# An attention and two feed-forward stages on one core: order of work at the tile ends, GpSimd's weight sums paced by steps, one load moved behind the ring

## The chip, the core and the metric

The kernel runs on 1 core of one Trainium2 chip. The metric is the device time of one execution in microseconds (us). A core has five engines: TensorE (PE: matmuls; its weight loads are PEld), VectorE (DVE), ScalarE (ACT), GpSimd (POOL) and SyncE (SP), which here issues most DMAs. The engines run side by side and wait for each other by semaphores.

## The reference

Three stages follow each other, all in float32:

```python
k_p, v_p = mean of 8 neighbouring rows of k, v          # q, k, v: (8, 8, 576, 64)
attn = softmax(q @ k_p.T / 8);  x = attn @ v_p          # x: 4608 tokens x 512
h = x @ w_in;  g = maximum(0.01 * h, h);  y = g @ w_out # w_in 512x2048
out = (((y @ w1) * (y @ w2)) @ w3) @ w_out2             # w1, w2 512x1024, w3 1024x1024
```

`(h @ w3) @ w_out2` is computed as `h @ (w3 @ w_out2)`.

## The kernel before

Each float32 operand of a large matmul is split into a high part (fp32r) and a low part, what is left of it. A product is three matmuls: high x high, high x low, low x high (`high_low`, L593 to L601). So each operand needs an instruction for its high part (a copy, on ScalarE) and one for its low part (a subtract, on VectorE for activations, on GpSimd for weights).

**Start.** Up to about 117 us w3 is transposed and multiplied with w_out2 (`fold`), and the first five pairs of heads go through attention. The result, `w3_w_out_scratch`, lies in DRAM.

**First half.** The 4608 tokens are nine tiles of 512. A tile has STEPS = 16 steps, one for each 128 columns of the hidden layer. `first(s)` (L690) is 12 matmuls that make h of step s in one of two banks of PSUM; `second(s)` (L706) is 12 matmuls that add g of step s to the four sums of the tile (banks 0 to 3). TensorE's order in a tile (L817 to L831) is, for f = 0 to 15: first of step f + 1, then second of step f. At f = 15 the first() is already the next tile's. `second` has four column blocks m of three matmuls each; it waits for both parts of g.

Between first and second ScalarE and VectorE turn h into g (`step` L887, `leaky` L1142):
- ScalarE copies 0.01 h to SBUF (`a_copied`); VectorE takes the maximum with h in place (L1145, `g_ready`);
- ScalarE copies the high part (`high_of_g`, `g_high`); VectorE subtracts it (L1140, `low_of_g`, `g_low`).

At f = 14 the next tile's x is split too: `high_of_tile` (ScalarE, four copies) and `low_of_tile` (VectorE, four subtracts, L1152); both stand ahead of the copy and the maximum of that step. first() at f = 15 waits for each of the four parts before its three matmuls. After the last step `copy_sums` takes banks 0 and 2 (ScalarE) and 1 and 3 (VectorE, L1165) out to `io`, behind that step's `low_of_g`; SP stores them as y.

**Attention beside it.** In tiles 0 to 5 and the first 12 steps of tile 6 one pair of heads takes four steps (j = f % 4) of attention: at j = 0 six query transposes and one of the keys (`qk`, L614, L616) ahead of first(), the scores (L627) between first() and second(); at j = 3 the values' product (`pv`, L655) between them. VectorE has at j = 0 the copy of the queries (L1067), the values' sum (L1061), and after `leaky` maximum and subtract over the scores (L1074, L1077); at j = 1 `normalize` (L1086 to L1093) and after `leaky` six of nine transposes of the probabilities (L1114, `turn_probs(n, 0)`); at j = 2 the other three (`turn_probs(n, 1)`) ahead of `leaky`, and behind it the keys' sum (L1052); at j = 3 the copy of x (L1121) ahead of `leaky`. `qk` of the next pair waits for that copy, `pv` for the transposes.

**GpSimd** first splits the weights w_in and w_out into their sixteen slots. Then it runs 16 times `prep(n)` (L330): four sums and differences of 128x128 blocks of w1 and w2, one cast of 896 columns (L345), one subtract (L347), one store; each is followed by the three DMA issues that load the data of two preps later. Eight `split_wf(f)` follow (L352): load 128 rows of w3 @ w_out2, cast, subtract, store. Before the change all 24 follow each other as fast as their data allow. The only other work of GpSimd comes with the second half (`sum_y`).

**Second half.** From about 1001 us the tokens go through the second network in five pairs of token blocks (BLOCKS, 512 and four times 448 columns) with a Strassen-like scheme: for each of eight groups of a pair, seven `block` products (L722, matmuls L750) of six matmuls instead of eight; after four groups (a half) `rows` (L754, matmuls L771) multiplies with w3 @ w_out2. Each group needs two loads of 896 KB (`load_ring`, into one of RING = 5 buffers), each half four loads of 512 KB (`load_wf`). Block 0 of group g waits for ring loads 2g and 2g + 1.

**SP's order at the change.** SP issues in program order, and a wait holds all that is behind it. During the last tile: y of the first pair, ring loads 0 to 4, and after the last step `load_wf(0)`, `store_tile` (four stores of 256 KB), a wait until these are stored. In the loop (L570 to L585) each group issues two ring loads once the seventh block of its group is done, and at the first group of each later half `load_wf`.

Of the kernel before, what the change touches and what calls it, by code (L numbers as in the profile page):

```python
# [40 lines left out]
LEAK = 0.01  # L41
# [5 lines left out]
def build(nc, q, k, v, w_in, w_out1, w1, w2, w3, w_out2, out):  # L47
# [6 lines left out]
    KT = DM // P  # L54
    STEPS = FF // P
# [37 lines left out]
    with ExitStack() as ctx:  # L93
# [203 lines left out]
        def rows_before(half):  # L297
            return sum(h < half for h, _ in ROW_BLOCKS)
# [11 lines left out]
        def _(pool):  # L310
# [19 lines left out]
            def prep(n):  # L330

                f, j, buf = n // 2, n % 2, raw[:, n % 2, :, :].rearrange("p a (c m) -> p (a c) m", m=P)
                a21, a11, a12, a22, s1, s2, s3, s4 = (buf[:, i, :] for i in range(8))
                pool.wait_ge(prep_in[j], 3 * DMA * (f + 1))
                pool.tensor_tensor(s1, a21, a22, ALU.add).then_inc(prep_sum, 1)
                pool.tensor_tensor(s3, a11, a21, ALU.subtract).then_inc(prep_sum, 1)
                pool.wait_ge(prep_sum, 4 * n + 1)
                pool.tensor_tensor(s2, s1, a11, ALU.subtract).then_inc(prep_sum, 1)
                pool.wait_ge(prep_sum, 4 * n + 3)
                pool.tensor_tensor(s4, a12, s2, ALU.subtract).then_inc(prep_sum, 1)  # L340
                seven = buf[:, 1:8, :].rearrange("p c m -> p (c m)")
                if n:
                    pool.wait_ge(prep_stored, DMA * n)
                pool.wait_ge(prep_sum, 4 * n + 4)
                pool.tensor_copy(staged[:, 0, :], seven).then_inc(prep_high, 1)  # L345
                pool.wait_ge(prep_high, n + 1)
                pool.tensor_tensor(staged[:, 1, :], seven, staged[:, 0, :], ALU.subtract).then_inc(prep_low, 1)  # L347
                pool.wait_ge(prep_low, n + 1)
                pool.dma_start(wc_dram[f, j], staged.bitcast(F32).rearrange("p r n -> p (r n)")
                               ).then_inc(prep_stored, DMA)  # L350
# [63 lines left out]
            for half in range(2):  # L414
                split(half, STEPS - 2 + half, STEPS - 2 + half)
                load_prep(half)
            for n in range(2 * STEPS2):
                prep(n)
                if n + 2 < 2 * STEPS2:
                    load_prep(n + 2)  # L420
            for e in (0, 1):
                pool.wait_ge(fold_stored[e], DMA * F2 // P // 2)
            for f in range(STEPS2):
                split_wf(f)
            for pair in range(len(BLOCKS)):
                sum_y(pair)
# [3 lines left out]
        def _(sp):  # L430
# [116 lines left out]
            def load_wf(half):  # L547
                for f in range(4):
                    sp.dma_start(wf[:, f].bitcast(F32), wfs_dram[half % 2 * 4 + f]).then_inc(wf_in, DMA)
# [13 lines left out]
            for n in range(RING):  # L563
                sp.wait_ge(g_used, last + 10 + n)
                load_ring(n)
            sp.wait_ge(g_used, last + STEPS)
            load_wf(0)
            store_tile(TILES - 1, y_rows(TILES - 1))
            sp.wait_ge(io_stored, BASE + 4 * DMA * TILES)
            for pair in range(len(BLOCKS)):  # L570
                for half in range(2):
                    for f in range(4):
                        group = STEPS2 * pair + 4 * half + f
                        sp.wait_ge(block_done, made(group, 6))
                        for n in (2 * group + RING, 2 * group + RING + 1):
                            if n < 2 * GROUPS:
                                load_ring(n)
                        if f == 0 and 2 * pair + half > 0:
                            sp.wait_ge(rows_done, rows_before(2 * pair + half))
                            load_wf(half)  # L580
                    if half == 0 and pair + 1 < len(BLOCKS):
                        sp.wait_ge(y_low, 7 * (pair + 1))
                        load_y(pair + 1)
                    if half == 1:
                        store_rows(2 * pair + 1)  # L585
# [7 lines left out]
        def _(pe):  # L593
# [109 lines left out]
                                    ps[:, FIRST + slot % 2, :], kt == 0, kt == KT - 1)  # L703
                last.then_inc(first_done, 1)

            def second(s, slot, tile):  # L706

                pe.wait_ge(g_high, s + 1)
                pe.wait_ge(g_low, s + (BASE + 1))
                for m in range(KT):  # L710
                    if slot == 0 and m < 2:

                        pe.wait_ge((out_act, out_dve)[m], 2 * tile + BASE)
                    cols = slice(m * P, (m + 1) * P)
                    last = high_low([(slots[:, slot, 1, 0, cols], slots[:, slot, 1, 1, cols],
                                      g_h[:, slot % 2, :], g_l[:, slot % 2, :])],
                                    ps[:, m, :], slot == 0, slot == STEPS - 1)
                    if slot == STEPS - 1 and m < KT - 1:
                        last.then_inc(sum_done, 1)
                last.then_inc(g_used, 1)  # L720
# [96 lines left out]
            def tile(t, pairs, after):  # L817
                for f in range(STEPS):
                    s = STEPS * t + f
                    n = PAIRS * t + (EARLY + f // 4)  # L820
                    attend = f // 4 < pairs
                    stages = {"qk": lambda: qk(n), "scores": lambda: scores(n), "pv": lambda: pv(n)}
                    if attend and f % 4 in BEFORE:
                        stages[BEFORE[f % 4]]()
                    if f + 1 < STEPS:
                        first(s + 1, f + 1, None)
                    else:
                        after()
                    if attend and f % 4 in BETWEEN:
                        stages[BETWEEN[f % 4]]()  # L830
                    second(s, f, t)  # L831

            with pe.Fori(0, TILES - 3) as t:
                tile(t, PAIRS, lambda: first(STEPS * t + STEPS, 0, t + 1))
# [12 lines left out]
        def _(act):  # L847
# [3 lines left out]
            def copy(dst, src, scale=1.0):  # L851
                return act.activation(dst, src, ACT.Copy, scale=scale)  # L852
# [28 lines left out]
            def high_of_g(s, b):  # L881
                act.wait_ge(g_ready, s + (BASE + 1))
                if not (isinstance(s, int) and s < 2):
                    act.wait_ge(g_used, s + (BASE - 1))
                copy(g_h[:, b, :], g[:, b, :]).then_inc(g_high, 1)

            def step(s, b, scale):  # L887


                act.wait_ge(first_done, s + 1)  # L890
                if not (isinstance(s, int) and s < 2):
                    act.wait_ge(g_low, s + (BASE - 1))
                copy(g[:, b, :], ps[:, FIRST + b, :], scale).then_inc(a_copied, 1)
                high_of_g(s, b)

            def high_of_tile(tile, steps):
# [45 lines left out]
            def tile(t, pairs):  # L942
                for f in range(STEPS):
                    s = STEPS * t + f
                    n = PAIRS * t + (EARLY + f // 4)
                    j, attend = f % 4, f // 4 < pairs
                    if attend and j == 0:
                        copy_qk(n)
                    if attend and j == 1:
                        exp(n)  # L950
                    if f == STEPS - 2:
                        high_of_tile(t + 1, s + 2)
                    if attend and j == 3:
                        copy_x(n)
                    step(s + 1, (f + 1) % 2, LEAK)
                copy_sums(t, True)

            last = BASE + (TILES - 1) * STEPS
# [80 lines left out]
        def _(dve):  # L1039
# [99 lines left out]
                    dve.wait_ge(g_used, s + (BASE - 1))  # L1139
                dve.tensor_tensor(g_l[:, b, :], g[:, b, :], g_h[:, b, :], ALU.subtract).then_inc(g_low, 1)  # L1140

            def leaky(s, b):  # L1142

                dve.wait_ge(a_copied, s + 1)
                dve.tensor_tensor(g[:, b, :], g[:, b, :], ps[:, FIRST + b, :], ALU.max).then_inc(g_ready, 1)  # L1145
                low_of_g(s, b)

            def low_of_tile(tile, steps):
# [43 lines left out]
            def tile(t, pairs):  # L1192
                for f in range(STEPS):
                    s = STEPS * t + f
                    n = PAIRS * t + (EARLY + f // 4)
                    j, attend = f % 4, f // 4 < pairs
                    if attend and j == 0:
                        copy_q(n)
                        pool_values(n)
                    if attend and j == 1:  # L1200
                        normalize(n)
                    if f == STEPS - 2:
                        low_of_tile(t + 1, s + 2)
                    if attend and j == 2:
                        turn_probs(n, 1)
                    if attend and j == 3:
                        copy_x(n)
                    leaky(s + 1, (f + 1) % 2)
                    if attend and j == 0:
                        shift(n)  # L1210
                    if attend and j == 1:
                        turn_probs(n, 0)
                    if attend and j == 2 and (f // 4 < pairs - 1 or pairs == PAIRS):
                        pool_keys(n + 1)
                copy_sums(t, STEPS * t + STEPS, True)

            def low_of_y(pair, i):
                size, m = BLOCKS[pair], MOVING[i]
# [84 lines left out]
```

## Time and profile before

| | us |
|---|---|
| median of 3 timed runs | 1549.99 |
| lowest and highest | 1547.82, 1559.25 |
| the profiled execution | 1560.52 |
| its span, first to last instruction | 1558.5 |
| TensorE busy with matmuls | 1517.3 |
| VectorE busy | 928.7 |
| ScalarE busy | 445.1 |
| GpSimd busy | 277.5 |

The profile is one execution of the kernel and has its own time. Its timeline merges neighbouring instructions of one kind: start, length, engine, line, shapes and their count, and in brackets for how long the engine had been idle before and what ended that. A matmul is shown somewhat longer than it holds TensorE, since the next one starts ahead of its end: 12 matmuls of one first() or second() are shown with 3.0 us and follow each other at 2.76. The mean granted TensorE clock is 0.991 of full speed.

### The profile page before, as it was taken

How to read it: one execution, taken by the hardware profiler on the slowest of the kernel's cores; microseconds unless marked ns; L12 is line 12 of the kernel's file. 1: busy time of each engine (PE TensorE's matmuls, PEld its weight loads, DVE VectorE, ACT ScalarE, POOL GpSimd, SP SyncE). 2: the span in 40 equal slices, each digit the busy share in tenths (PEclk: the TensorE clock that was granted, in tenths of full speed). 3: DMA queues.
4: the chain of work that ended last, by engine and by line, in shares of the span. 5: the costliest groups of instructions: out<-in, count | busy, mean ns of one | idle time of the engine just before them, and what ended most of it. 6: DMA issues, size and time to landing. Idle time of an engine off the chain costs nothing.

```text
span 1558.5 us, 20641 instructions
## 1 busy us (share of the span) xinstructions
PE 1517.3 (97%) x7564; PEld 1247.3 (80%) x7564; DVE 928.7 (60%) x1351; ACT 445.1 (29%) x780; POOL 277.5 (18%) x286
## 2 busy tenths in 40 slices
PE   7999989999999999999999999999999999999999
PEld 5677867878787778787878888878898888888987
DVE  6778888887887878778863233442542533525423
ACT  3322222322322323223223232322232322323221
POOL 5859788330000000000000002002002001020000
PEclk9999999999999999999999999999999999999999
DMA  7754654542222312222211010454565475556532
GB/s 220 212 147 131 208 195 167 191 139 53 65 80 55 89 42 76 66 52 92 54 42 55 1 53 29 158 202 179 188 228 217 149 283 196 197 188 263 209 125 109
DMA packets 101532, 210.56 MB, mean 135 GB/s; under 512 B 45152, under 2 KB 49248, under 8 KB 101472
## 3 DMA queue, kind: packets, MB, share of 16 engines
q1 hardware_dynamic: 93024, 176.18, 33.5%
q0 software_dynamic: 8448, 33.56, 6.3%
q8 instruction: 39, 0.64, 0.2%
q14 instruction: 21, 0.17, 0.0%
HBM read 161.48 MB, written 48.23 MB: 135 GB/s over the span
## 4 chain that ended last, share of the span: by engine, by line
PE 84%; DVE 10%; issue 4%; ACT 2%; DMA 1%; SPq 0%; DVEq 0%; ACTq 0%
PE ps L599 43%; PE ps L750 23%; PE ps L771 13%; DVE att L1114 2%; PE ps L655 2%; PE ps L627 1%; DVE g L1145 1%; ACT fr L852 1%; DVE fr L1152 1%; PE ps L614 1%; DVE att L1077 1%; DVE att L1086 1%; ACT att L862 1%; DVE att L1074 1%; DVE fr L1140 1%
## 5 line engine op out<-in xcount | busy, mean ns | idle before, releaser
L599 PE MATMUL ps<-fr 128*128 128x512 f32 x3648 | 872.4, 396 | 17.9 <-DVE fr L1140 9.0
L599 PEld LDWEIGHTS ps<-fr 128*128 128x128 f32 x3648 | 682.5, 190 | 178.8 <-issue 20.6
L750 PE MATMUL ps<-fr 128*128 128x448 f32 (+1 forms) x1680 | 354.7, 371 | 3.8 <-issue 3.8
L750 PEld LDWEIGHTS ps<-fr 128*128 128x128 f32 x1680 | 316.3, 189 | 39.6 <-issue 5.3
L771 PE MATMUL ps<-fr 128*128 128x512 f32 x864 | 199.4, 389 | 0.0
L376 POOL TENSOR_TENSOR att<-fr 128x896 f32<-128x896 f32 (+1 forms) x5 | 10.9, 2173 | 1016.7 <-DMA fr<-y_scratch 1016.7
L771 PEld LDWEIGHTS ps<-fr 128*128 128x128 f32 x864 | 162.2, 188 | 33.2
L1140 DVE TENSOR_TENSOR fr<-g,fr 128x512 fp32r<-128x512 f32 x144 | 114.3, 794 | 101.0 <-ACT fr L852 101.0
L1145 DVE TENSOR_TENSOR g<-g,ps 128x512 f32<-128x512 f32 x144 | 98.5, 684 | 119.7 <-ACT g L852 118.4
L852 ACT ACTIVATE fr<-g 128x512 fp32r<-128x512 f32 x144 | 91.0, 632 | 248.8 <-DVE g L1145 246.7
L852 ACT ACTIVATE att<-ps 128x448 f32<-128x448 f32 (+3 forms) x222 | 98.9, 461 | 217.3 <-PE ps L750 135.7
L852 ACT ACTIVATE g<-ps 128x512 f32<-128x512 f32 x152 | 90.5, 595 | 242.6 <-PE ps L599 242.5
L1114 DVE STREAM_TRANSPOSE att<-att 32x384 f32<-32x384 f32 x243 | 137.8, 567 | 3.4
L852 ACT ACTIVATE fr<-att 128x448 fp32r<-128x448 f32 (+3 forms) x100 | 65.5, 663 | 180.0 <-DVE att L1247 133.9
L1242 DVE TENSOR_TENSOR att<-att,ps 128x448 f32<-128x448 f32 (+1 forms) x40 | 25.4, 635 | 103.2 <-PE ps L750 103.2
L1230 DVE TENSOR_TENSOR fr<-att,fr 128x448 fp32r<-128x448 f32 (+1 forms) x80 | 51.1, 639 | 52.4 <-ACT fr L852 52.4
L1239 DVE TENSOR_TENSOR att<-att,ps 128x448 f32<-128x448 f32 (+1 forms) x40 | 25.2, 630 | 94.6 <-PE ps L750 94.6
L1061 DVE TENSOR_REDUCE att<-att 72x128 f32<-72x1024 f32 x32 | 63.0, 1969 | 3.8 <-DMA att<-in_v 3.8
L1052 DVE TENSOR_REDUCE att<-att 72x128 f32<-72x1024 f32 x32 | 62.5, 1953 | 2.9 <-DMA att<-in_k 2.9
L862 ACT ACTIVATE att<-att 96x864 f32<-96x864 f32 x32 | 29.6, 926 | 95.9 <-DVE att L1077 95.9
L1086 DVE TENSOR_REDUCE att<-att 96x12 f32<-96x864 f32 x32 | 33.5, 1048 | 29.8 <-ACT att L862 29.8
L627 PEld LDWEIGHTS ps<-att 64*96 64x96 f32 x768 | 36.1, 165 | 12.0 <-issue 10.5
(71 smaller groups left out, 877.2 us busy)
## 6 DMA issues: line engine op xcount, KB each, us to landing
fr<-w_w_sums_scratch SPq DMA_DIRECT2D x80, 896.0 KB, 6.3
fr<-w_w_out_split_scratch SPq DMA_DIRECT2D x40, 512.0 KB, 8.4
w_w_sums_scratch<-fr POOLq DMA_DIRECT2D x16, 896.0 KB, 4.1
att<-in_k SPq DMA_DIRECT2D x32, 288.0 KB
att<-in_q SPq DMA_DIRECT2D x64, 144.0 KB, 3.8
att<-in_v SPq DMA_DIRECT2D x32, 288.0 KB
y_scratch<-io SPq DMA_DIRECT2D x36, 256.0 KB, 2.3
io<-x_scratch SPq DMA_DIRECT2D x8, 1024.0 KB, 5.3
```

Of the source, the lines that this page charges most:

```text
L599: last = pe.matmul(dst, s_, m_, start=start and j == 0 and e == 0, stop=stop and j == len(terms) - 1 and e == 2)
L627: last = pe.matmul(ps[0:ROWS, SECOND + h, u * SP:(u + 1) * SP], q_t[dims, u * ROWS:(u + 1) * ROWS], k_t[dims, :], start=True, stop=True)
L750: done = pe.matmul(dst, st, mv, start=i < 3 and j == 0 and e == 0, stop=j == 1 and e == 2, skip_group_check=True)
L771: done = pe.matmul(ps[:, n % 4, :], st, mv, start=f == 0 and e == 0, stop=f == 3 and e == 2, skip_group_check=True)
L852: return act.activation(dst, src, ACT.Copy, scale=scale)
L1052: dve.tensor_reduce(k_sum[:, :].rearrange("p (h d) -> p h d", h=2), raw_k[:, :, :].rearrange("p h (j d) -> p h d j", d=D), AX_X, ALU.add). ...
L1061: dve.tensor_reduce(v_sum[:, :, :], raw_v[:, :, :].rearrange("p h (j d) -> p h d j", d=D), AX_X, ALU.add).then_inc(values_pooled, 1)
L1086: dve.tensor_reduce(row_sum[:, :], probs[:, :, :, 0:SP].rearrange("p h u c -> p (h u) c"), AX_X, ALU.add).then_inc(sum_ready, 1)
L1114: last = dve.transpose(dst[keys, :, rows], src[rows, :, keys])
L1140: dve.tensor_tensor(g_l[:, b, :], g[:, b, :], g_h[:, b, :], ALU.subtract).then_inc(g_low, 1)
L1145: dve.tensor_tensor(g[:, b, :], g[:, b, :], ps[:, FIRST + b, :], ALU.max).then_inc(g_ready, 1)
L1230: dve.tensor_tensor(low, sums[:, (n % 2, 2 + n % 2)[t], 0:size], high, ALU.subtract).then_inc(prod_low, 1)
```

## The change

Five edits:
- At f = 14 the copy (ScalarE) and the maximum (VectorE) of step 15 stand ahead of the high and low parts of the next x, and the high and low parts of g(15) behind them.
- At f = 14 the last three transposes of the probabilities stand behind `leaky`, not ahead of it; the values' product at f = 15 stands between the second and the third column block of second(15), not ahead of it.
- At f = 15 VectorE copies its two sums out between the maximum and the low part of the next tile's first g; ScalarE's order there is as before.
- GpSimd waits for `first_done` ahead of every prep and every split. With `first_done` counting first() of all steps, prep 0 to 2 wait for 6, 8 and 10 of them, the others for 16 x tile + 2, 4, 6, 8 or 10 in tiles 1, 2 and 3 (three in the last); the splits for 2, 4, 6 and 8 in tiles 4 and 5.
- SP issues `load_wf(0)` in the loop, behind the first group's two ring loads, instead of ahead of `store_tile`. Its own wait for the last step goes.

```diff
             for n in range(2 * STEPS2):
+                tile, place = (0, n + 2) if n < 3 else divmod(n + 2, 5)
+                pool.wait_ge(first_done, STEPS * tile + 2 * place + 2)
                 prep(n)
...
             for f in range(STEPS2):
+                pool.wait_ge(first_done, STEPS * (4 + f // 4) + 2 * (f % 4) + 2)
                 split_wf(f)
...
-            sp.wait_ge(g_used, last + STEPS)
-            load_wf(0)
             store_tile(TILES - 1, y_rows(TILES - 1))
...
-                        if f == 0 and 2 * pair + half > 0:
-                            sp.wait_ge(rows_done, rows_before(2 * pair + half))
+                        if f == 0:
+                            if 2 * pair + half > 0:
+                                sp.wait_ge(rows_done, rows_before(2 * pair + half))
                             load_wf(half)
...
-            def second(s, slot, tile):
+            def second(s, slot, tile, between=None):
...
+                    if between and m == KT // 2:
+                        between()
                     cols = slice(m * P, (m + 1) * P)
...
-                    if attend and f % 4 in BETWEEN:
-                        stages[BETWEEN[f % 4]]()
-                    second(s, f, t)
+                    between = stages[BETWEEN[f % 4]] if attend and f % 4 in BETWEEN else None
+                    if between and f + 1 < STEPS:
+                        between()
+                    second(s, f, t, between if f + 1 == STEPS else None)
...
-            def step(s, b, scale):
+            def step(s, b, scale, between=None):
...
                 copy(g[:, b, :], ps[:, FIRST + b, :], scale).then_inc(a_copied, 1)
+                if between:
+                    between()
                 high_of_g(s, b)
...
-                    if f == STEPS - 2:
-                        high_of_tile(t + 1, s + 2)
                     if attend and j == 3:
                         copy_x(n)
-                    step(s + 1, (f + 1) % 2, LEAK)
+                    step(s + 1, (f + 1) % 2, LEAK, (lambda: high_of_tile(t + 1, s + 2)) if f == STEPS - 2 else None)
...
-            def leaky(s, b):
+            def leaky(s, b, between=None):
...
                 dve.tensor_tensor(g[:, b, :], g[:, b, :], ps[:, FIRST + b, :], ALU.max).then_inc(g_ready, 1)
+                if between:
+                    between()
                 low_of_g(s, b)
...
-                    if f == STEPS - 2:
-                        low_of_tile(t + 1, s + 2)
-                    if attend and j == 2:
+                    if attend and j == 2 and f < STEPS - 2:
                         turn_probs(n, 1)
                     if attend and j == 3:
                         copy_x(n)
-                    leaky(s + 1, (f + 1) % 2)
+                    between = {STEPS - 2: lambda: low_of_tile(t + 1, s + 2),
+                               STEPS - 1: lambda: copy_sums(t, STEPS * t + STEPS, True)}
+                    leaky(s + 1, (f + 1) % 2, between.get(f))
+                    if attend and f == STEPS - 2:
+                        turn_probs(n, 1)
...
-                copy_sums(t, STEPS * t + STEPS, True)
```

## Rows read from the trace of the kernel before

**Rows 1.** The page: shares of the chain that ended last, by engine.
```profile
PE 84%; DVE 10%; issue 4%; ACT 2%; DMA 1%; SPq 0%; DVEq 0%; ACTq 0%
```

**Rows 2.** Timeline (start us, length us, engine, line), TensorE: query transposes of some pairs.
```profile
180.75 0.66 PE L614 MATMUL ps<-ident,att 96*128 96x96 f32 x6
...
214.90 0.84 PE L614 MATMUL ps<-ident,att 96*128 96x96 f32 x6
...
268.28 0.66 PE L614 MATMUL ps<-ident,att 96*128 96x96 f32 x6
...
293.47 0.66 PE L614 MATMUL ps<-ident,att 96*128 96x96 f32 x6
...
324.41 0.70 PE L614 MATMUL ps<-ident,att 96*128 96x96 f32 x6
...
734.68 0.66 PE L614 MATMUL ps<-ident,att 96*128 96x96 f32 x6
```

**Rows 3.** Timeline, all engines: the end of tile 3, GpSimd idle.
```profile
506.77 16.62 PE L599 MATMUL ps<-fr 128*128 128x512 f32 x72
...
518.04 2.20 ACT L852 ACTIVATE fr<-io 128x512 fp32r<-128x512 f32 x4 [2.71 <-PE ps L599]
519.47 2.50 DVE L1152 TENSOR_TENSOR fr<-io,fr 128x512 fp32r<-128x512 f32 x4
...
522.00 1.74 DVE L1114 STREAM_TRANSPOSE att<-att 32x384 f32<-32x384 f32 x3
...
523.79 1.19 PE L655 MATMUL ps<-att 72*64 72x288 f32 x8 [0.40 <-DVE att L1114]
...
525.75 1.97 DVE L1052 TENSOR_REDUCE att<-att 72x128 f32<-72x1024 f32 x1
...
525.89 3.02 PE L599 MATMUL ps<-fr 128*128 128x512 f32 x12 [0.92 <-DVE fr L1140]
527.64 0.44 DVE L1121 TENSOR_SCALAR att<-ps 128x288 f32<-128x288 f32 x1
```

**Rows 4.** Timeline, all engines: the end of tile 0, GpSimd at a prep.
```profile
199.62 5.96 DVE L1152 TENSOR_TENSOR fr<-io,fr 128x512 fp32r<-128x512 f32 x4
...
201.34 1.20 POOL L345 CAST fr<-raw 128x896 fp32r<-128x896 f32 x1
...
203.23 0.93 PE L599 MATMUL ps<-fr 128*128 128x512 f32 x3 [0.40 <-DVE fr L1152]
...
209.61 5.49 PE L599 MATMUL ps<-fr 128*128 128x512 f32 x12 [1.00 <-DVE fr L1140]
```

**Rows 5.** Timeline, all engines: inside tile 1, steps 2 to 4, GpSimd at preps.
```profile
254.92 2.12 POOL L347 TENSOR_TENSOR fr<-raw,fr 128x896 fp32r<-128x896 f32 x1
255.32 2.27 DVE L1140 TENSOR_TENSOR fr<-g,fr 128x512 fp32r<-128x512 f32 x1 [0.70 <-ACT fr L852]
...
259.73 0.47 POOL L335 TENSOR_TENSOR raw<-raw 128x128 f32<-128x128 f32 x1
...
261.71 0.93 POOL L345 CAST fr<-raw 128x896 fp32r<-128x896 f32 x1
262.72 2.10 POOL L347 TENSOR_TENSOR fr<-raw,fr 128x896 fp32r<-128x896 f32 x1
...
265.42 3.03 PE L599 MATMUL ps<-fr 128*128 128x512 f32 x12 [0.93 <-DVE fr L1140]
```

**Rows 6.** Timeline, TensorE: second(15) at the end of tile 4.
```profile
628.04 4.60 PE L599 MATMUL ps<-fr 128*128 128x512 f32 x12 [0.92 <-DVE fr L1140]
```

**Rows 7.** Timelines of SP's queue and of TensorE, second half.
```profile
1006.84 1.74 SPq L549 DMA_DIRECT2D fr<-w_w_out_split_scratch  x4
...
1019.66 29.78 SPq L544 DMA_DIRECT2D fr<-w_w_sums_scratch  x8
...
1024.35 20.87 PE L750 MATMUL ps<-fr 128*128 128x512 f32 x84 [2.58 <-issue]
...
1259.96 8.75 PE L750 MATMUL ps<-fr 128*128 128x448 f32 x42 [0.72 <-issue]
```

## The prediction

> **What bounds the kernel now.** I read the chain of work that ended last first: 84% of it is TensorE, 10% VectorE, 4% issue [rows 1]. So only what makes TensorE stand still, or run slow, can be won, and I looked for those moments in TensorE's timeline. In the nine token tiles of the first half the first query transpose of every fourth step (L614) is a clock mark. Inside a tile two marks are 293.47 - 268.28 = 25.19 us apart, with TensorE full; a tile of sixteen steps would take 4 x 25.19 = 100.76 us. Measured against that [rows 2]:
> - over the end of tile 0: 214.90 - 180.75 = 34.15, 8.96 us lost;
> - inside tile 1: 293.47 - 214.90 = 78.57, against 3 x 25.19 3.00 lost;
> - over its end: 324.41 - 293.47 = 30.94, 5.75 lost;
> - tiles 2 to 5: 734.68 - 324.41 = 410.27, 7.23 lost: four ends at 1.4 and one clock drop of 1.6, below.
>
> That is 24.94 us. After 735 us no tile has attention at its end, and the waits of that stretch list none of TensorE's up to the second half.
>
> **What a tile end costs, without GpSimd** [rows 3]. GpSimd has nothing to do at the end of tile 3. The 72 matmuls that begin at 506.77 are second(12), first(14), second(13), first(15), second(14), first(16), each 12 x 0.23 = 2.76 us, so first(15) is done at 517.80 and first(16) at 523.32. From 518.04 ScalarE takes the four high parts of the next x (2.20 us), VectorE from 519.47 the four low parts (2.50), then the last transposes of the probabilities (522.00, 1.74), and only then the maximum of step 15. The values' product (L655) waits for the transposes until 523.79; second(15) waits for the low part of that maximum until 525.89. Idle 0.40 + 0.92, and with the switches between the kinds of matmul about the 1.4 of above.
>
> **What GpSimd adds.** At the end of tile 0 the same four low parts take 5.96 instead of 2.50 us, because GpSimd's cast and subtract for the weight sums (L345, L347) lie in the same stretch; TensorE stops between the parts of first(16), and second(15), at 209.61, takes 5.49 us for 12 matmuls instead of 3.02, so it ran at the lower clock level after those stops [rows 4]. Inside tile 1 a subtract that began at 254.92 stretched VectorE's low part of g to 2.27 us (a low part of x, of the same shape, takes 0.63 in quiet), and second(3) was 0.93 late at 265.42 [rows 5]. The 3.0 us inside tile 1 are of this kind.
>
> **The change, part by part.**
>
> *Maximum ahead of the low parts, transposes behind.* No instruction is added. At the end of an attended tile I lay the durations of [rows 3] in the new order. An instruction of 512 columns counts 0.6 to 0.7. ScalarE: copy of step 15 517.95 to 518.5, highs at 0.55 each until 520.75, high of g(15) until 521.4. VectorE: the long transposes end at 519.43 as before; maximum until 520.1, four lows at 0.625 each until 522.65 (the first 520.8), low of g(15) until 523.3, last transposes until 525.0. TensorE: second(14) ends at 520.56; first(16) starts at 520.8 instead, 0.26 late, since the first low comes one maximum later; it ends at 523.6, when g(15)'s low part is 0.3 us old. So second(15) starts at once.
>
> *Values' product in the middle of second(15).* Its first two column blocks take 1.38 us, until 524.97; the product is then ready but for 0.05. It takes 1.15, the other two blocks 1.38: second(15) ends at 527.6 against 525.89 + 2.76 = 528.65 before. Left at each end: 0.26 + 0.05 + some 0.1 for one more switch = 0.4, saved 1.0. What is late next: VectorE then has the keys' sum (1.97) and the copy of x_pair (0.44), until 527.4, and the next query transposes wait for that copy; they start at 527.6. This cover is 0.2 us thin. If it is gone, the end costs what the copy is late, bounds 0 to 1; I take 0, since both times follow from the same rows.
>
> *Sums copied out ahead of g(16)'s low part.* Two copies of 0.6 to 0.7 go in front of it. In the layout above it ends at 530.2; second(16) wants it after the query transposes, first(17) and the scores, at 532.4. 2.2 us of cover, so nothing; on ScalarE only the four highs stand differently, and the next query copy is done at 530.6 for scores at 531.2. The ends of tiles 6 and 7 have no attention and no idle time now; in the new order the first low part is 2.1 us after first(15), the maximum's low 4.6, wanted at 2.72 and 5.44: 0.
>
> *GpSimd paced.* Each of 16 preps now waits until first() of an odd step 1, 3, 5, 7 or 9 is done (tile 0 from step 5), each wf split for one of steps 1, 3, 5, 7 of tiles 4 and 5. Behind the waiting instruction GpSimd has only its own later preps and splits and their DMAs; SP wants their results at the last tile, some 400 us after the last now ends. So no tile end has GpSimd in it any more: tile 0's end costs 0.4 instead of 8.96, and the clock drop goes with its stops (tile 4's second(15) took 4.60 us [rows 6], behind the same small stops as tile 3's, so part of this is chance). In the steps themselves, an undisturbed prep has its cast 2.0 us after its first sum and its subtract 3.0 to 5.1 after [rows 5]. VectorE's low part of g is due 2.1 us after first(), so it can meet the cast: at most 0.93 late. Wanted only 6.7 after. The delay runs on through the softmax to the next low part, ready at 11.4 and wanted at 12.2. In the other kind of step (after the nine transposes) low of g is due at 4.8 to 5.5 and the subtract ends at 5.1: it waits 0.3 us of 0.8. So 0 by this layout. Bounds: below, 0 as in the marks of tile 0; above, 0.93 as at 265.42 for each of 16 preps, 15 us. I take 0.5 in all, for the layout gives covers in each case. The splits have half a prep's columns and hit the same places: within the same 0.5.
>
> Here a rule speaks against pacing alone. The Trainium skill (SBUF — State Buffer, Who interferes with whom) says that a VectorE instruction with two SBUF inputs and a GpSimd instruction that reads SBUF exclude each other for the whole instruction, whichever began first, while a VectorE reduction never does. By it a low part that meets cast and subtract in a row could be kept out of both; that result is the second rival below.
>
> *w3@w_out's load behind the ring.* SP now issues four 512 KB loads of wf at 1006.84, then four 256 KB stores of y, and waits for the stores; the loads of ring 5 and 6 go out at 1019.66. TensorE stands until 1024.35, 2.58 us, which is ring 5's landing 4.7 us after its issue [rows 7]. With wf behind, 3.1 MB in 12.8 us becomes 1 MB in some 4.3, so the stores are down by about 1012. Then SP waits for eight blocks of the product; five more of 6 x 0.227 = 1.36 us stand between them and the stop at 1021.77, so that is 1015.0. Ring 5 lands at 1019.7: the 2.58 go. wf is wanted at 1024.35 + 20.87 = 1045.2, less the stop, and lands by some 1031. Behind it ring 7, issued at 1024.3, is wanted 6.8 later. The later halves already have this order (two ring loads, four of wf, then a ring load one group later), and wait for it 0 to 0.72 [rows 7]. I take 0.3: saved 2.3, bounds 1.9 to 2.6.
>
> **Sum.** Lost now 24.94 + 2.58 = 27.5. Left: six ends at 0.4 = 2.4, inside the tiles 0.5, ring 0.3: 3.2. Saved 24.3. The profiled execution took 1560.52 (span 1558.5 and 2.0 around it), so it would be 1536.2. The median of the three timed runs, 1549.99, is 10.5 less; nothing shows what these runs lacked. Clock drops (2.5 twice, 1.6) are the part that may differ from run to run. I take the whole saving off the median: 1549.99 - 24.3 = 1526, rounded.
>
> **Rivals.**
> 1. *The ends gain less than laid out* (the copy of x_pair late, or the product waiting; the two clock drops absent in the timed runs already). For it: covers of 0.05 to 0.3 us, and 10.5 us between profile and median. Against: each duration is one the trace repeats at tiles 2, 3, 5. Six ends at 0 instead of 1.0 and 5 of clock: 24.3 - 11 = 13; 1537.
> 2. *The low part of g is kept out by cast and subtract together.* It would be done 5.8 after first() and the softmax behind it pushes the next low to 13.8, wanted at 12.2: 1.6 for each of ten preps in such steps, 16 us; 24.3 - 16 = 8; 1542. Against: at the end of tile 0 the third low part got in between the cast (until 202.54) and the subtract: TensorE went on at 203.23 [rows 4].
> 3. *Slower:* each collision also drops the clock. A late second() then costs 0.93 and the 2.47 of 5.49 - 3.02, 3.4 us, at 16 preps 54: 24.3 - 54 gives 1580. It decides from 1.5 us per prep. Against: the stops of 0.9 inside tile 1 were followed by 12 matmuls in 3.03, at full clock [rows 5].
> 4. *The waits don't pace*: GpSimd falls behind so that preps reach the tile ends. From first sum to the end of its subtract a prep needs 5.1 us [rows 5] of the 12.6 that it has; only its load could do it. Gain of the order alone, 6 + 2.3: 1542.
>
> **Chances.** Forecast 0.72; first rival 0.14; second and fourth 0.11; third 0.03. The range takes in rivals 1 and 2 in part and 9 us below, for runs that hold more clock drops than the profile: 1517 to 1541. About 1% (15.5 us) is what a measurement of this kernel can tell from no change; faster than 1534.5 needs a gain of two thirds of the sum: 0.8. Within 1%: 0.17. Slower by more: 0.03.
>
> **What would show it.** Right: marks of L614 some 101.2 us apart in all six tiles, no second() of 12 matmuls above 3.1 us, L1152 at 2.50 in every tile, L655 directly between two halves of second(15), GpSimd's rows in sixteen groups that end before step 11, and at most 0.3 idle before L750 near 1022. Wrong: idle before L599 by L1140 at the paced steps, an L1140 of over 1.7 us, query transposes that wait for L1121, or ring idle moved to the next group at over 1 us.

## The result, and the profile after

| | before | after |
|---|---|---|
| median | 1548.88 (6 runs) | 1533.33 (6 runs) |
| lowest and highest | 1546.46, 1559.25 | 1531.79, 1537.02 |
| ratio | | 0.9905, 95% interval 0.9882 to 0.9928 |
| span of the profiled execution | 1558.5 | 1531.3 |

The change saves 15.5 us in the medians. The forecast was 1526, a saving of 24.3, so the kernel is faster as forecast, but by two thirds of what was forecast. The two profiled executions lie 27.2 us apart. Both numbers have to be explained.

Chain shares by engine, the page of the changed kernel (against [rows 1]):

```profile
PE 87%; DVE 7%; issue 2%; ACT 2%; DMA 1%; POOL 0%; SPq 0%; DVEq 0%; ACTq 0%
```

TensorE's timeline, changed kernel: query transposes (now L616) at the marks of [rows 2]:

```profile
181.64 0.66 PE L616 MATMUL ps<-ident,att 96*128 96x96 f32 x6
...
207.33 0.66 PE L616 MATMUL ps<-ident,att 96*128 96x96 f32 x6
...
282.90 0.66 PE L616 MATMUL ps<-ident,att 96*128 96x96 f32 x6
...
308.55 0.66 PE L616 MATMUL ps<-ident,att 96*128 96x96 f32 x6
```

Over the end of tile 0 the marks are 25.69 us apart, over that of tile 1 25.65, and inside tile 1 (207.33 to 282.90) three times 25.19. An end costs 0.5 where it cost 8.96 and 5.75.

The end of tile 3 in the changed kernel, all engines, same place as [rows 3]:

```profile
501.18 0.60 ACT L857 ACTIVATE g<-ps 128x512 f32<-128x512 f32 x1 [2.66 <-PE ps L601]
501.68 2.18 ACT L857 ACTIVATE fr<-io 128x512 fp32r<-128x512 f32 x4
502.65 0.69 DVE L1150 TENSOR_TENSOR g<-g,ps 128x512 f32<-128x512 f32 x1
503.26 2.49 DVE L1159 TENSOR_TENSOR fr<-io,fr 128x512 fp32r<-128x512 f32 x4
...
504.09 4.38 PE L601 MATMUL ps<-fr 128*128 128x512 f32 x18 [0.23 <-DVE fr L1159]
505.67 0.68 DVE L1145 TENSOR_TENSOR fr<-g,fr 128x512 fp32r<-128x512 f32 x1
506.38 1.74 DVE L1119 STREAM_TRANSPOSE att<-att 32x384 f32<-32x384 f32 x3
508.15 1.94 DVE L1057 TENSOR_REDUCE att<-att 72x128 f32<-72x1024 f32 x1
...
508.40 1.19 PE L657 MATMUL ps<-att 72*64 72x288 f32 x8
```

These rows agree with the layout of the prediction. First(16) is 0.23 late by the first low part (L1159; 0.26 was said). Its 12 matmuls and the first six of second(15) are one piece of 18: second(15) does not wait. The product (L657) follows at once; the transposes (L1119) ended 0.28 before. The low parts take 2.49 us at each of the six ends. GpSimd stands idle across the ends where it ran before; its timeline around the end of tile 0:

```profile
210.95 0.45 POOL L335 TENSOR_TENSOR raw<-raw 128x128 f32<-128x128 f32 x1 [42.60 <-PE ps L601]
```

Second half, TensorE, against [rows 7]: the stop of 2.58 us is gone, the first half of the first pair is one piece of 150 matmuls, and the page has 0.2 us of idle time ahead of L754 in all:

```profile
985.08 34.46 PE L754 MATMUL ps<-fr 128*128 128x512 f32 x150
```

### The profile page after: what moved, and what is told of

Its sections match the earlier page's. It is cut to its first block, busy times and chain, and to the rows that moved or that the text cites. A ratio compares the mean times of both kernels' runs of the same rounds, so it can differ in the third digit from the quotient of the medians.

```text
span 1531.3 us, 20664 instructions
## 1 busy us (share of the span) xinstructions
PE 1505.3 (98%) x7564; PEld 1241.8 (81%) x7564; DVE 920.2 (60%) x1351; ACT 442.9 (29%) x780; POOL 275.0 (18%) x286
## 4 chain that ended last, share of the span: by engine, by line
PE 87%; DVE 7%; issue 2%; ACT 2%; DMA 1%; POOL 0%; SPq 0%; DVEq 0%; ACTq 0%
PE ps L601 46%; PE ps L754 23%; PE ps L775 13%; PE ps L657 2%; PE ps L629 2%; DVE att L1119 1%; PE ps L616 1%; ACT fr L857 1%; DVE g L1150 1%; DVE att L1082 1%; DVE att L1091 1%; DVE att L1066 1%; DVE att L1079 1%; ACT att L867 1%; DMA att<-in_v 1%
## 5 line engine op out<-in xcount | busy, mean ns | idle before, releaser
L601 PEld LDWEIGHTS ps<-fr 128*128 128x128 f32 x3648 | 678.0, 188 | 165.0 <-issue 14.3
L754 PE MATMUL ps<-fr 128*128 128x448 f32 (+1 forms) x1680 | 352.7, 370 | 0.2
L754 PEld LDWEIGHTS ps<-fr 128*128 128x128 f32 x1680 | 315.2, 188 | 35.2 <-issue 1.2
L775 PE MATMUL ps<-fr 128*128 128x512 f32 x864 | 199.4, 389 | 0.0
L1145 DVE TENSOR_TENSOR fr<-g,fr 128x512 fp32r<-128x512 f32 x144 | 108.9, 756 | 89.9 <-ACT fr L857 89.9
L1119 DVE STREAM_TRANSPOSE att<-att 32x384 f32<-32x384 f32 x243 | 137.9, 567 | 3.4
L376 POOL TENSOR_TENSOR att<-fr 128x896 f32<-128x896 f32 (+1 forms) x5 | 10.8, 2170 | 669.4 <-DMA fr<-y_scratch 669.4
L629 PEld LDWEIGHTS ps<-att 64*96 64x96 f32 x768 | 36.0, 165 | 12.0 <-issue 10.5
```

The costliest lines, as they stand in the source:

```text
L601: last = pe.matmul(dst, s_, m_, start=start and j == 0 and e == 0, stop=stop and j == len(terms) - 1 and e == 2)
L629: last = pe.matmul(ps[0:ROWS, SECOND + h, u * SP:(u + 1) * SP], q_t[dims, u * ROWS:(u + 1) * ROWS], k_t[dims, :], start=True, stop=True)
L754: done = pe.matmul(dst, st, mv, start=i < 3 and j == 0 and e == 0, stop=j == 1 and e == 2, skip_group_check=True)
L775: done = pe.matmul(ps[:, n % 4, :], st, mv, start=f == 0 and e == 0, stop=f == 3 and e == 2, skip_group_check=True)
L1119: last = dve.transpose(dst[keys, :, rows], src[rows, :, keys])
```

## The experiments

The table gives, from the profile of each kernel, what is lost against 25.19 us per mark: at the ends of tiles 0 to 5, and in all between the first and the last mark. The first mark counted is that of step 4 of tile 0 (130.38 us in the profile shown), the last that of step 0 of tile 6 (734.68). "Timed" is the median. Each group of runs had its own runs of the kernel before, with medians 1548.89, 1548.25 and 1547.99.

| kernel | ends of tiles 0, 1, 2, 3, 4, 5 | all | timed | ratio, 95% interval |
|---|---|---|---|---|
| before (the profile shown) | 9.0, 5.8, 1.4, 1.4, 3.0, 1.4 | 24.9 | | |
| base_a | 4.5, 5.1, 1.4, 1.4, 1.4, 1.4 | 17.9 | 1549.15 | 0.9996 (0.9967 to 1.0025) |
| base_b | 3.8, 3.1, 1.4, 1.4, 1.4, 1.4 | 16.1 | one run | |
| ring_only | 6.5, 1.4, 1.4, 1.4, 1.4, 1.4 | 14.3 | 1547.57 | 0.9977 (0.9951 to 1.0003) |
| pace_only | 3.0, 1.4, 1.4, 1.4, 1.4, 1.4 | 10.3 | 1542.84 | 0.9961 (0.9936 to 0.9987) |
| order_only | 2.3, 2.8, 0.5, 0.5, 0.5, 0.5 | 7.8 | 1537.71 | 0.9927 (0.9904 to 0.9949) |
| no_pace | 4.2, 2.6, 0.5, 0.5, 0.5, 0.5 | 10.8 | 1538.10 | 0.9933 (0.9906 to 0.9960) |
| no_max | 1.0, 1.1, 1.1, 1.1, 1.1, 1.1 | 6.8 | 1536.79 | 0.9929 (0.9902 to 0.9956) |
| no_split | 1.7, 1.6, 1.6, 1.6, 1.7, 1.6 | 10.2 | 1538.72 | 0.9942 (0.9921 to 0.9962) |
| late_old | 6.2, 4.4, 5.9, 1.4, 1.4, 1.4 | 20.6 | 1551.76 | 1.0018 (1.0001 to 1.0035) |
| late_new | 5.9, 3.1, 4.6, 0.5, 0.5, 0.5 | 15.0 | 1544.58 | 0.9967 (0.9951 to 0.9984) |
| no_ring | 0.5, 0.5, 0.5, 0.5, 0.5, 0.5 | 3.3 | 1534.51 | 0.9898 (0.9875 to 0.9922) |
| after_a | 0.5, 0.5, 0.5, 0.5, 0.5, 0.5 | 3.3 | 1532.86 | 0.9904 (0.9876 to 0.9932) |

### Was the profile of before an ordinary execution?

base_a and base_b are the kernel before, unchanged; after_a is the changed kernel again.

> The kernel before, unchanged. Theory one (chance): the profiled execution of before lost more at the ends of tiles 0 and 1 and by clock drops than an ordinary one; a new profile comes with another span, nearer 1546, and with other losses between the L614 marks at 180.75, 214.90, 293.47 and 324.41. Theory two (the profiling itself lengthens this kernel): the new profile is near 1558 again with the same 8.96 and 5.75 us at these ends, while the timed runs stay at 1547 to 1550.

> The kernel before, a third profile. Two profiles so far lost 24.9 and 17.9 us between the first and the last L614 mark; ends of tiles 2, 3 and 5 were 1.40 to 1.45 in both. If chance in GpSimd's free run is the cause: tiles 2, 3, 5 again at 1.4, the ends of tiles 0 and 1 at yet other values between 1.4 and 9. If the first profile was an outlier of one kind only: about 18 again.

> The changed kernel again, for its spread. If the loss before was the part that varies and the change took it away: profile again with six ends at 0.46 to 0.51, 3 to 4 us lost between the first and the last L614 mark (before: 24.9 and 17.9 in two profiles), median 1532 to 1534. If the after profile was a lucky one: losses of 8 us or more.

It was not. Tiles 2, 3 and 5 repeat to 0.05 us, but the ends of tiles 0 and 1, where GpSimd runs free, come out differently each time. Timeline of base_b, all engines, the end of tile 0, against [rows 4]:

```profile
181.61 0.66 PE L614 MATMUL ps<-ident,att 96*128 96x96 f32 x6
...
199.36 2.09 POOL L347 TENSOR_TENSOR fr<-raw,fr 128x896 fp32r<-128x896 f32 x1
...
199.90 3.90 DVE L1152 TENSOR_TENSOR fr<-io,fr 128x512 fp32r<-128x512 f32 x4
...
202.14 2.99 PE L599 MATMUL ps<-fr 128*128 128x512 f32 x12 [2.02 <-DVE fr L1152]
...
210.59 0.66 PE L614 MATMUL ps<-ident,att 96*128 96x96 f32 x6
```

Here the subtract began 0.54 us ahead of the first low part and held only that one up: four lows in 3.90 us, not 5.96, and no lower clock behind it. The marks are 28.98 apart, 3.8 lost instead of 8.96. Theory one (chance) holds. Theory two (the profiling itself lengthens the kernel by the same amount each time) falls: base_b's profiled execution took 1550.27, and the runs of before on the same chip 1545.39 to 1554.83. A smaller share of it stays open. In all six profiles with a free running GpSimd the profiled execution lay above the median, by 2.3 to 11.6 us; in the eight with a paced GpSimd it lay between 2.3 below and 2.5 above.

In the four profiles with the first half of before (these two, the one shown, ring_only) the loss is 24.9, 17.9, 16.1 and 14.3; without the one shown the mean is 16.1. More than half of what the one shown has more is lower clock. Its second(15) took 5.49 us twice (granted clock 0.50) and 4.60 once (0.63 in that stretch) against 3.02, 6.5 us in all. The three others have one such second(15) each, at the end of tile 1 in base_a and base_b and of tile 0 in ring_only (4.61), worth 1.4 to 1.6 us. TensorE, base_a and then base_b:

```profile
315.80 4.39 PE L599 MATMUL ps<-fr 128*128 128x512 f32 x12 [0.92 <-DVE fr L1140]
...
312.81 4.62 PE L599 MATMUL ps<-fr 128*128 128x512 f32 x12 [0.92 <-DVE fr L1140]
```

So 5.0 of the 8.8 us between 24.9 and 16.1 are clock. The other 3.8 are stops and stretched low parts: without the clock the ends of tiles 0 and 1 were 6.5 and 3.3 in the one shown, against 4.5 and 3.7 in base_a, 3.8 and 1.5 in base_b. The changed kernel repeats its 3.3. The timed runs say the same: 73 of before, in three groups, lie between 1542.2 and 1565.9 us, the twelve of the changed kernel between 1531.8 and 1537.0.

### Each part alone

pace_only, ring_only and order_only put one part of the diff into the kernel before: the two `pool.wait_ge(first_done, ...)` lines; `load_wf(0)` behind the ring; all edits of ScalarE, VectorE and TensorE.

> GpSimd's waits alone. If the sum of my prediction holds for timed runs: tile 0's and 1's ends fall from 8.96 and 5.75 to the quiet 1.4 and the 3.0 inside tile 1 go, 14.9 us less, near 1534. If the timed runs of before lack the 10.5 us that lie between their median and the profile just there: 3 to 6 us less, near 1544. Its profile: all six ends near 1.4 in either case, span near 1543.

> load_wf(0) behind the ring alone: 2.3 us less (1546.5); the idle of 2.58 before L750 near 1022 gone and no new one over 0.3. Rival: the wait moves to the next group and nothing is saved (1549).

> The order at the tile ends alone (maximum, transposes, product, sums), GpSimd free running. Quiet ends 0.5 instead of 1.4, four of them 3.7 us; at tiles 0 and 1 the low parts still meet GpSimd, so 1 to 3 us there. Near 1543. If orders matter only once GpSimd is paced: 1545 to 1546.

Pacing alone brings all ends to the quiet 1.4 but for the first, with the same stops and a lower clock behind them (TensorE, pace_only):

```profile
202.82 1.19 PE L658 MATMUL ps<-att 72*64 72x288 f32 x8 [0.39 <-DVE att L1117]
204.93 4.61 PE L602 MATMUL ps<-fr 128*128 128x512 f32 x12 [0.92 <-DVE fr L1143]
```

Its timed saving, 6.0 us, is what was expected if ordinary runs lack what the profile has more. Order alone saves 11.2, twice the 6 that was expected and three times what the quiet ends explain (4 x 0.9 = 3.7). Against the 16.1 of before its profile loses 4.6 less at and around the ends of tiles 0 and 1, and has 0.6 less behind the last mark. That makes 8.9; where the other 2.3 of the timed saving sit is not shown. The ring alone takes the stop away in its profile and saves 1.3 us in the medians, with 1 inside the interval: that is not told from nothing.

### Each part taken out

```diff
# no_pace
-                pool.wait_ge(first_done, STEPS * tile + 2 * place + 2)
-                pool.wait_ge(first_done, STEPS * (4 + f // 4) + 2 * (f % 4) + 2)
# no_max: both tile splits back ahead of step() and leaky() at f = STEPS - 2
+                    if f == STEPS - 2:
+                        low_of_tile(t + 1, s + 2)
# no_split
-                    if between and f + 1 < STEPS:
+                    if between:
                         between()
-                    second(s, f, t, between if f + 1 == STEPS else None)
+                    second(s, f, t)
# no_ring: load_wf(0) back ahead of store_tile, with its wait
```

> The change without GpSimd's waits. Order alone gave 0.9927 and the ring alone 0.9977. If the effects add: 0.9904, so the waits add nothing beyond what the order has taken; if the waits still take what order alone left at the ends of tiles 0 and 1 (2.3 and 2.8 us in its profile, of which 1.8 and 2.3 are GpSimd's): 3 to 4 us above after_a, ratio 0.993.

> The change with the high and low parts of the next x back ahead of the copy and the maximum of step 15; transposes still behind, product still in the middle. By my layout the maximum then ends at 522.7, the low part of g(15) near 524.1 and the transposes near 525.9, so at each end second(15) is 0.7 us late and the product waits another 0.4: ends at 1.4 to 1.7 instead of 0.5, some 6 us in all, near 1539. If the maximum's place is worth nothing: 1533.

> The change with the product back ahead of second(15). It then waits for the transposes (ready 1.4 us after first(16) in my layout): each end 1.9 instead of 0.5, six ends 8.4 us, near 1541. If the product's place is worth nothing: 1533.

> The change with load_wf(0) back ahead of the stores of y. The stops before L750 in that place were 2.58, 1.98, 1.12 and 2.09 us in four profiles: 1 to 2.6 us above the changed kernel, near 1535. If the move is worth nothing: 1533.

On one chip: 1532.86 with all parts, 1538.10 without the pacing (5.2 more, where 3 to 4 were expected; 7.5 in the profiles), 1536.79 without the maximum's place (3.9), 1538.72 without the product's (5.9). The last two lose 0.6 and 1.15 us per end in the profile, the same in all six to 0.05: 3.5 and 6.9. Both were expected dearer (6 and 8.4). No_max also loses 0.6 between the last mark and the second half. Where the time sits is plain in no_split's timeline of TensorE:

```profile
504.86 2.97 PE L601 MATMUL ps<-fr 128*128 128x512 f32 x12 [0.23 <-DVE fr L1159]
508.95 1.19 PE L657 MATMUL ps<-att 72*64 72x288 f32 x8 [1.11 <-DVE att L1119]
510.07 3.02 PE L601 MATMUL ps<-fr 128*128 128x512 f32 x12
```

The product waits 1.11 us for transposes that now stand behind everything. So this edit is not a gain of its own: it pays for the transposes' new place. For the ring, medians 1534.51 (no_ring) and 1532.86 (after_a) point to 1.65 us, but the ratios (0.9898 and 0.9904, on different chips) point the other way. The stop is gone in the profile; its worth in time stays open.

### GpSimd put onto the tile ends on purpose

late_old is pace_only, late_new the changed kernel, each with:

```diff
-                pool.wait_ge(first_done, STEPS * tile + 2 * place + 2)
+                pool.wait_ge(first_done, STEPS * tile + 2 * place + 8)
```

> The order of before, GpSimd's preps held back by three more steps (wait for 6 more first()), so that the fifth prep of tiles 0, 1 and 2 starts when first(15) is done. If a prep beside the low parts of the next x is what made the ends dear: these three ends cost 4 to 9 us instead of 1.4 to 3.0 in pace_only, in the same way in all three, the others 1.4; 10 to 20 us above pace_only, near 1557. If not: as pace_only, 1543.

> The same late preps in the changed kernel. If order and pacing are independent: the same 10 to 20 us on top of 1533. If the new order also makes an end less sensitive (order alone lost 2.3 and 2.8 us where before lost 4.5 to 9.0 and 5.1 to 5.8): the three ends at 2 to 3.5 instead of 0.5, 1539 to 1542.

The ends of tiles 0, 1 and 2, where the fifth prep now begins with first(15) done, cost 6.2, 4.4, 5.9 and 5.9, 3.1, 4.6; those of tiles 3 to 5 stay at 1.4 and 0.5. (The wait for six more first() is six steps later, some 38 us, not three as the expectation of late_old says.) The same work, moved to another place, makes a paced kernel that is no faster than before. This is the cause shown by itself. Timed, late_old is 8.9 us over pace_only and late_new 11.7 over after_a; the chips differ, and by the ratios it is 8.8 and 9.8. That is just under the 10 to 20 expected. The second half of the expectation for late_new falls: the new order is no less sensitive (12.1 us above its quiet ends, the old one 12.2). Some 4 us of either are matmuls that ran at a lower clock behind the stops. The timeline of late_new, all engines, at the end of tile 0:

```profile
197.82 0.93 POOL L345 CAST fr<-raw 128x896 fp32r<-128x896 f32 x1
197.95 5.04 DVE L1159 TENSOR_TENSOR fr<-io,fr 128x512 fp32r<-128x512 f32 x4
...
198.83 2.41 POOL L347 TENSOR_TENSOR fr<-raw,fr 128x896 fp32r<-128x896 f32 x1
...
199.44 0.93 PE L601 MATMUL ps<-fr 128*128 128x512 f32 x3 [0.97 <-DVE fr L1159]
...
201.94 6.54 PE L601 MATMUL ps<-fr 128*128 128x512 f32 x15 [1.56 <-DVE fr L1159]
```

Cast, first low part, subtract, second low part: they take turns. The first low part, asked for at 197.95, is done at 199.4, behind the cast; the subtract ends at 201.24 and the second low part 0.7 later. The 15 matmuls that follow take 6.54 us; at the end of tile 1 the same 15 behind the same two stops take 3.69, and of tile 2 5.28 (granted clock 0.52, 1.00 and 0.67). That is the 2.8 us between the ends of tiles 0 and 1.

## Why the prediction was right, and where it was off

**The layout of a tile end: right.** 0.4 us forecast, 0.46 to 0.51 measured, six times, in three profiles. The cover of the query transposes held (they follow second(15) at once).

**Pacing: right.** Losses inside the tiles were put at 0.5; they are 0.36 in tile 0 (steps 4 to 8, where the first two preps run, the first right behind the last weight split; 0 in late_old and late_new, where both come later) and 0.15 in tile 4. The collision foreseen at 2.1 us after first() happens, but the low part of g comes first and it is the cast that waits (1.48 instead of 0.93 us; GpSimd's timeline, changed kernel):

```profile
160.06 0.45 POOL L335 TENSOR_TENSOR raw<-raw 128x128 f32<-128x128 f32 x1 [5.52 <-PE ps L601]
...
162.02 1.48 POOL L345 CAST fr<-raw 128x896 fp32r<-128x896 f32 x1
```

The 0.15 has a cause that I did not name: a split of wf met `normalize`, not a low part of g. All engines, changed kernel, tile 4:

```profile
547.22 1.28 POOL L364 TENSOR_TENSOR fr<-raw,fr 128x512 fp32r<-128x512 f32 x1
547.45 1.97 DVE L1098 TENSOR_TENSOR att<-att 96x864 f32<-96x864 f32 x1
```

L1098 takes 1.05 in quiet. That the splits "hit the same places" was wrong, at a price of 0.15. It is not paid each time: in after_a GpSimd waited 4.68 us for that split's load instead of 5.90, the subtract (545.11 to 546.39) was over before `normalize` got there, and the tile lost nothing.

**Low parts between cast and subtract.** The second rival (1542), two turns lost in a row, did not come. In late_new's rows the low part got in between cast and subtract, and in none of the profiles did a low part take longer than 2.93 us, where cast, subtract and the low part itself would be 0.93 + 2.10 + 0.69 = 3.7. The exclusive turn between a VectorE instruction with two SBUF inputs and a GpSimd instruction that reads SBUF, which the Trainium skill states (SBUF — State Buffer, Who interferes with whom), is what late_new's rows show, one instruction at a time.

**The ring: the stop went, but the saving is not sized.** The 2.58 us stop is gone in each of the seven profiles with the new order of SP. It had a second price: the 84 matmuls behind it took 20.87 us [rows 7]; behind shorter stops (1.12, 1.46, 1.51 in pace_only, no_ring, late_old) the same 84 take 19.3. So 1.6 more were in reach, and 1.2 us of ring waits in three later groups are absent after (they come and go: none in base_b, 0.9 in no_split). For the profiled executions that makes second halves of 557.3 and 551.7 us, 5.6 apart instead of 2.3. With 21.5 between the marks it is the 27.2 between the spans; 0.5 lost ahead of the first mark and 0.5 gained behind the last cancel. Over all profiles the second half takes 555.3 us with the load ahead of the stores and 551.9 behind, seven of each: 3.4. The timed runs show 1.3 (ring_only) and 1.65 (no_ring), neither told from nothing.

**Behind the last mark: a gain put at nothing.** The prediction took 0 for the ends of tiles 6 and 7. From the last mark to the second half it is 266.5 to 266.6 us in all profiles with the next x ahead of the maximum and 266.0 in all with the maximum first: 0.5 gained.

**The step that failed: "I take the whole saving off the median".** The sum was made of one execution, and the term "lost now 24.94" was the largest of four profiles of the same first half. The three others lost 16.1 in the mean: 12.8 saved with 3.3 left, and with 3.4 for the second half and 0.5 behind the last mark 16.7; measured 15.5. Since those three executions also lay 2.3 to 5.0 us above their medians, 16.1 may still be high. Of the 8.8 us between 24.9 and 16.1, 5.0 are clock (three drops against one), the rest is where the free running preps met the low parts. That the time fell into the range all the same is owed in part to the range's width: it reached up to 1541 for the rivals. The text had the hint, 10.5 us between profile and median, and said that nothing shows what the runs lacked; that was too little. The rows did tell which terms could vary: the clock drops, which came at one of four like ends, and the ends of tiles 0 and 1, where a free running engine stood by chance, while tiles 2, 3 and 5 agreed to 0.05 us. The first rival named the absent clock drops and was half right in that: the other profiles had one drop of 1.4 to 1.6 us, not none and not three. Its other half, ends that gain less than laid out, did not come.

**Do the parts add?** Order and pacing do, as far as these runs can tell: 0.9927 x 0.9961 = 0.9888, and no_ring, which has both and nothing else, gives 0.9898 (0.9875 to 0.9922). With the ring's 0.9977 the product is 0.9866 against 0.9905, but by the intervals of the four ratios that gap is uncertain by about 0.005. The profiles of order_only and no_pace lose only 2.3 and 2.8, 4.2 and 2.6 at the ends of tiles 0 and 1 with a free running GpSimd. late_new excludes that the new order is robust in itself, so two profiles can be luck; timed, pacing is worth about the same in either order (6.0 and 5.2).

## What to carry to other kernels

A loss in a profile has two kinds of terms: those that repeat from tile to tile, and those that depend on where a free running engine stands. Take the first at full value and the second as the mean of several profiles, and when profile and median disagree by half of the forecast saving, size the forecast by the median. In this kernel work of GpSimd that reads SBUF cost 0.3 to 0.5 us in all beside a full TensorE as long as it stayed out of the few places where VectorE has a row of two-input subtracts without cover. One wait on a counter put it there; the same wait with another number made the kernel no better than without pacing (late_old 1.0018 of before, 1.0001 to 1.0035; late_new 0.9967 where no_pace has 0.9933).

## What was not expected of the hardware

The same small stops are followed by matmuls at full speed or partly at the lower clock. Stops of 0.4 and 0.92 us came before 12 matmuls of 3.0 us at most ends, and before 12 of 4.6 at the end of tile 4 in the first profile (granted clock 0.63 over that stretch) and of tile 0 in pace_only (0.61). It adds 1.6 us to an end of 1.4, so a stop's price is more than its length, and varies. The first mark itself lay between 128.2 and 133.1 us in thirteen profiles and at 138.2 in ring_only, whose code up to there is that of before (130.4 to 131.3 in three profiles): what happens ahead of it can cost one execution more than most parts of this change are worth, and its cause is open.
